# Weight pieces queued in POOL's order, and 16 unused elements ahead of the second layer's split weights

**Profiler page.** The page is one execution under the profiler, slowest core; times in us unless marked ns, Lnnn a source line. Parts: engine busy times, 40 slices in busy tenths (PEclk is TensorE's granted clock), DMA queues, the critical chain, the costliest instruction groups (busy, mean ns, idle before and its releaser), DMA issues. The chain is left out here.

```text
span 1004.3 us, 15484 instructions
## 1 busy us (share of the span) xinstructions
PE 951.4 (95%) x5224; PEld 851.7 (85%) x5224; DVE 670.2 (67%) x1132; ACT 375.2 (37%) x658; POOL 531.6 (53%) x401
## 2 busy tenths in 40 slices
PE   7989999999999999999999999999989998989998
PEld 5868878878888887788888889989889898989988
DVE  6866567656577556757755587757778666656666
ACT  4743435433444334333322234233423324223231
POOL 2444355534545554433333467575866758667671
PEclk9999999999999999999999999999999999989999
DMA  6613323233233222132222211212132121221212
GB/s 214 190 57 105 103 80 106 86 126 109 87 99 108 86 76 91 63 95 63 63 63 63 74 43 43 84 42 85 42 108 81 42 84 43 97 93 42 84 42 84
DMA packets 44354, 83.98 MB, mean 84 GB/s; under 512 B 5008, under 2 KB 6416, under 8 KB 44304
## 3 DMA queue, kind: packets, MB, share of 16 engines
q1 hardware_dynamic: 43872, 82.95, 26.1%
q10 hardware_dynamic: 432, 0.43, 0.2%
HBM read 78.64 MB, written 4.72 MB: 83 GB/s over the span
## 5 line engine op out<-in xcount | busy, mean ns | idle before, releaser
L400 POOL TENSOR_TENSOR w_lo<-raw_w,w_hi 128x512 fp32r<-128x512 f32 x168 | 222.2, 1343 | 300.8 <-ACT w_hi L849 300.8
L614 PE MATMUL bank<-x_hi,w_hi 128*128 128x384 f32 (+3 forms) x816 | 297.2, 364 | 24.6 <-POOL w_lo L426 19.2
L614 PE MATMUL bank<-x_hi,w_lo 128*128 128x384 f32 (+3 forms) x816 | 290.0, 355 | 0.0
L614 PE MATMUL bank<-x_lo,w_hi 128*128 128x384 f32 (+3 forms) x816 | 289.8, 355 | 0.0
L614 PEld LDWEIGHTS bank<-x_hi,w_hi 128*128 128x128 f32 x816 | 154.0, 189 | 48.5 <-issue 20.1
L614 PEld LDWEIGHTS bank<-x_hi,w_lo 128*128 128x128 f32 x816 | 154.0, 189 | 15.8
L614 PEld LDWEIGHTS bank<-x_lo,w_hi 128*128 128x128 f32 x816 | 154.3, 189 | 14.0
L614 PE MATMUL bank<-w_hi,w2o_hi 128*128 128x384 f32 x384 | 131.1, 341 | 7.4 <-DVE acc L1204 5.9
L614 PE MATMUL bank<-w_hi,w2o_lo 128*128 128x384 f32 x384 | 130.1, 339 | 0.0
L614 PE MATMUL bank<-w_lo,w2o_hi 128*128 128x384 f32 x384 | 130.1, 339 | 0.0
L1107 DVE TENSOR_TENSOR acc<-bank,acc 128x512 f32 (+2 forms) x220 | 128.2, 628 | 0.0
(11 more groups left out here) (78 smaller groups left out, 1396.6 us busy)
## 6 DMA issues: line engine op xcount, KB each, us to landing
raw_w<-weights SPq DMA_DIRECT2D x240, 256.0 KB, 2.9
q_sb<-qT SPq DMA_DIRECT2D x16, 288.0 KB, 3.2
k_sb<-kT SPq DMA_DIRECT2D x32, 144.0 KB, 3.7
v_sb<-v_local SPq DMA_DIRECT2D x8, 390.0 KB, 4.6
out<-acc SPq DMA_DIRECT2D x2, 1536.0 KB, 6.7
v_sb<-v_strided SPq DMA_DIRECT2D x8, 325.0 KB, 4.1
out<-acc SPq DMA_DIRECT2D x4, 384.0 KB, 2.5
mask_sb<-consts_bf ACTq DMA_DIRECT2D x1, 224.0 KB, 4.4
```

Source lines behind the costliest of these rows:

```text
L400: nc.gpsimd.tensor_tensor(lo, raw_w[:, i, :], hi.bitcast(F32), ALU.subtract).then_inc(w_split[i], 1)
L614: mm = nc.tensor.matmul(ps[:, 0:width], w[:, col:col + P], x, start=(first and p == 0), stop=(last and p == 2), skip_group_check=True)
```

**Timings so far.**

| | before |
|---|---|
| time, median of 3 runs | 1006.69 us (1005.9 to 1007.15) |
| profiled execution | 1006.14 us, span 1004.3 us |
| PE busy | 951.4 us (95%) |
| DVE busy | 670.2 us (67%) |
| POOL busy | 531.6 us (53%) |
| ACT busy | 375.2 us (37%) |
| mean granted TensorE clock | 0.993 |
| weight pieces loaded | 240 of 256 KB, median 2.9 us from issue to landing |

**Task.**

```python
x = attention(q, k, v)                       # 2304 tokens x 512
xn = x / rms(x) * rms_g
g = xn @ w_gate                              # 1536 hidden features
x = (g * sigmoid(g) * (xn @ w_val)) @ w_out
h = x @ w_in                                 # 2048 hidden features
r = np.maximum(h, 0.0)
out = (r * r) @ w_out2
```

**Change tried.** Pieces 0 and 1 of part n+1 are now queued ahead of pieces 2 and 3 of part n, all loops over parts are unrolled on SyncE, and the store of a finished pair stands behind the loads of its successor's second part. `pad_h`, a tensor that nothing reads or writes, has 16 more elements in each partition, so that `w2_hi`, `w2_lo`, `w2o_hi`, `w2o_lo`, `s_raw` and `u3_sb` lie 64 bytes higher.

```diff
@@ -182,7 +182,7 @@
         u2_sb = sb("u2_sb", [P, TB])
         pad_u = sb("pad_u", [P, 2 * BLK - 2 * TB])
         hid2 = sb("hid2", [P, 4, TB])
-        pad_h = sb("pad_h", [P, 6 * BLK - 4 * TB])
+        pad_h = sb("pad_h", [P, 6 * BLK - 4 * TB + 16])
         w2_hi = sb("w2_hi", [P, 2, 14 * P], F32R)
         w2_lo = sb("w2_lo", [P, 2, 14 * P], F32R)
         w2o_hi = sb("w2o_hi", [P, 2, 2, PIECE], F32R)
@@ -365,26 +365,26 @@
             with sp.Fori(3, PARTS1) as part:
                 load_part1(part, EARLY * PARTS1 + part)
 
-            def load_part2(n, part):
-
-                for i in range(PIECES2):
-                    if i < PIECES1 or not isinstance(n, int) or n:
+            def load_part2(n, pieces):
+
+                for i in pieces:
+                    if i < PIECES1 or n:
                         sp.wait_ge(w_split[i], sent2(i, n))
-                    sp.dma_start(raw_w[:, i, :], weights2[part, i]).then_inc(w_in[i], 16)
+                    sp.dma_start(raw_w[:, i, :], weights2[n % PARTS2, i]).then_inc(w_in[i], 16)
 
             def store(tokens, tiles, added):
                 sp.wait_ge(out_added, CREDIT + TILES1 + added)
                 sp.dma_start(out[:, tiles, tokens], acc[:, tiles, tokens]).then_inc(stored, 16)
 
-            load_part2(0, 0)
-            load_part2(1, 1)
-            for pair in range(PAIRS):
-                with sp.Fori(2, PARTS2) as part:
-                    load_part2(PARTS2 * pair + part, part)
-                if pair < PAIRS - 1:
-                    for part in range(2):
-                        load_part2(PARTS2 * (pair + 1) + part, part)
-                    store(slice(PAIR * pair, PAIR * (pair + 1)), slice(0, KC), TILES2 * PARTS2 * (pair + 1))
+            load_part2(0, range(PIECES2))
+            load_part2(1, (0, 1))
+            for n in range(1, STEPS2):
+                if n + 1 < STEPS2:
+                    load_part2(n + 1, (0, 1))
+                load_part2(n, (2, 3))
+                pair, part = divmod(n - 1, PARTS2)
+                if pair and part == 1:
+                    store(slice(PAIR * (pair - 1), PAIR * pair), slice(0, KC), TILES2 * PARTS2 * pair)
             for j in range(2):
                 for d in range(0, KC, 2):
                     store(slice(T - PAIR + TB * j, T - PAIR + TB * (j + 1)), slice(d, d + 2),
```

**Effect.** The edit hardly moved the run time (-0.41%).

| | before | changed |
|---|---|---|
| time, median | 1006.72 us (8 runs) | 1003.17 us (8 runs) |
| ratio | | 0.9959, 95% interval 0.9947 to 0.9972 |
| span of the profiled execution | 1004.3 us | 1001.7 us |
| PE busy | 951.4 us | 950.0 us |
| DVE busy | 670.2 us | 695.3 us |

The kernel became 0.4% faster, not 3.5%. VectorE's busy time rose by 25 us and POOL's by 15 us, although neither got an instruction more.

What follows compares the result with a forecast made beforehand. TensorE, nearly full in the second layer, was taken to wait on late POOL. 21 steps at 16.05 us save 32 us, two earlier steps 2 to 3, perhaps a little idle time: 35 us together, giving 971.5 us, between 964 and 982.

Steps and rivals of the forecast that it cites:

- POOL is late because its weights are late, and the new order ends that: Second layer: POOL idles 4.93 us a step until in pieces land; queued earlier, they let it go on without a gap.
- POOL's 12 us of work a step leave room, so the next limit is far: Second layer: POOL is busy for about 12 us of each step, so it does not become the limit.
- The danger that POOL and VectorE hold each other up: Moved addresses or POOL work falling on VectorE's stretch POOL's 12 us beyond 17.6 us a step: about 1012 us; slower 0.03.
- The steps fall to 16.05 us, 32 us for 21 of them: Second layer: 21 steps of 17.58 us each all fall to the 16.05 us of one step, saving 32 us.
- the 24.5 us of waits that the prediction named: Second layer, TensorE: 18.6 us in 16 waits for POOL's low halves, 5.9 us in two for a pair's first additions.
- Two to three microseconds more from the steps ahead of these: The two steps before the 21 steps of the second layer should give 2 to 3 us.
- The store of a pair moves behind the weights, which frees most of 5.9 us: Output store moves behind a step's weights, removing most of 5.9 us of waits for a token pair's first additions.
- The 16 elements are worth nothing: The 16 elements only move addresses; no row prices them, and they were given nothing.

**Why the prediction was wrong.**

**Main cause.** The new loading order took the wait for weights away, and POOL's subtractions then ran at the same time as VectorE's squares of the hidden values. The squares of 1152 columns went from 1.36 to 2.44 us and those of 384 columns from 0.92 to 1.64 us (medians), the additions behind them came late, and TensorE waited 22.7 us for its banks where it had waited 18.6 us for weights. Holding POOL's subtraction for the weight sums until the squares are done, with no other edit, took the changed kernel from 1003.17 to 968.31 us: that is the gain of about 35 us that the change had made possible and the collision had taken.

- *POOL is late because its weights are late, and the new order ends that.* Right. POOL's idle time ahead of the sums, 4.93 us in one step, was gone, and so were TensorE's waits for POOL after the first steps. The same hold on POOL added to the kernel before gave no gain (1013.0 against 1007.5 us), so the later 35 us rest on the new order as well as on the hold.
- *POOL's 12 us of work a step leave room, so the next limit is far.* This is the step that failed. Busy time of one engine was compared with the length of a step, and not with when VectorE works on what it shares with POOL. Before the change the loads arrived just as VectorE began the squares, and POOL's subtraction of 128x1024 for the weight sums started 6.4 us after the squares did (764.26 and 757.87 us). In the changed kernel it started 1.2 us ahead of them (757.28 and 758.46 us) and lay on them. The danger that POOL and VectorE hold each other up was named, but only for the case that POOL's work grew beyond a whole step of 17.6 us; it was enough that 1.6 us were lost on VectorE in front of one addition.
- *The steps fall to 16.05 us, 32 us for 21 of them.* As a size of what TensorE can do this was sound and even cautious: with the collision out of the way all 21 steps took 15.72 us. It rested on one step alone, the one right after the longest (21.58 us), and it is more than the 24.5 us of waits that the prediction named. A part of the rest is the clock: behind its two long waits the kernel before ran at a granted clock of 0.50 (744.6 to 747.9 and 885.5 to 891.0 us). In the changed kernel the 21 steps took 17.28 us on average, 19 of them 16.9 us and the two that lead into a new pair 20.5 us. 21 times 1.23 us is 26 us of the miss.
- *Two to three microseconds more from the steps ahead of these.* Wrong in sign. They became 3.2 us longer (18.0 us where one had been 14.8 us), with TensorE waiting for VectorE and with the squares at up to 2.56 us, and with a granted clock of 0.50 from 598 to 601 us, where the kernel before had 1.00. A further 0.6 us came from the untouched part ahead of the second layer.
- *The store of a pair moves behind the weights, which frees most of 5.9 us.* Right, and worth more than the waits alone: they fell from 5.9 to 1.9 us, and the two steps that held them from 20.71 and 21.58 us to 17.02 and 16.88 us, 8.4 us together, since the stretch at the lower clock behind each wait went too. But 5.5 us of it were lost again two steps earlier, where a new pair begins: those two steps grew from 17.7 to 20.5 us. There a subtraction for the next pair's tokens on VectorE, right ahead of the squares, was stretched from 0.95 to 2.2 us as well. TensorE waited 3.0 us, and behind the wait the granted clock was 0.50 (710.5 to 713.5 us), which by an estimate cost 1.7 us: 20.46 us less 3.00 and less the 15.72 us of a step without waits. With POOL held these steps took 15.72 us like the rest.
- *The 16 elements are worth nothing.* Right. Alone they gave a ratio of 1.0001 (0.9987 to 1.0015), and the new order without them took 1001.21 us, with the long squares at 2.47 us.

TensorE felt mostly the lateness of the additions, and not the stretched squares as such. An exchange of two pieces of VectorE's program in the changed kernel showed it: with the first four additions ahead of the short squares, the long squares still took 2.44 us, and the kernel took 978.11 us, 25 of the 35 us.

What the two engines share was not measured by itself. These instructions of VectorE read two inputs from SBUF, the engines' on-chip memory, and their time grew by about what POOL's running subtraction still had to go: squares that started at 758.46 us, while POOL's instruction ended at about 759.7 us, took 2.44 us, 1.08 us more than alone. It was so each time: in all 24 long squares of the changed kernel POOL had 0.96 to 1.35 us to go, and they took 0.81 to 1.21 us more than 1.36 us, always 0.14 us less (within 0.01 us) than what POOL had to go. With POOL held, 23 of 24 started while POOL did nothing, and took 1.36 us. The Trainium skill, page "SBUF — State Buffer", section "Who interferes with whom", says that an instruction of VectorE with two SBUF inputs and one of GpSimd that reads SBUF exclude each other for their whole length, and that the first to issue goes first. This trace agrees, to within 0.15 us.

The trace of the kernel before had the warning in it: 6 of its 24 long squares were stretched. In the second layer's first step POOL's subtraction for the weight sums ran from 586.66 to 589.07 us, and the squares that started meanwhile took 2.47 us, the short ones behind them 1.64 us:

```profile
587.81 2.47 DVE L1234 SCALAR_TENSOR_TENSOR hid<-hid 128x1152 f32<-128x1152 f32 x1
590.20 1.64 DVE L1237 TENSOR_TENSOR hid<-hid 128x384 f32<-128x384 f32 x1
```

**What to carry to other kernels.**

Before crediting an engine with its earlier start, lay its new window over the neighbours' timelines: here POOL had slack in time, but VectorE's two-input instructions did not have slack against POOL. Look at the least and greatest duration of each instruction on the path, since an instruction of one shape that takes 1.36 us and at times 2.47 us is telling what it collides with. When a wait is replaced by another of the same size, try first to hold the newly early engine back to the moment when it is needed; two lines did it here and were worth ten times what the change gave alone, and nothing without the change.

**What the runs showed of the hardware.**

The collision works both ways, and who started first was not held up. In the kernel before, squares that started at 757.87 us took 1.36 us, and POOL's sum of 128x256 that started 0.2 us behind them took 1.75 us, where it took 0.74 us undisturbed. POOL's subtraction of 128x512 takes 1.29 us where it is not disturbed, and a pair of them took 3.98 us beside VectorE's squares. VectorE's additions, with one input from PSUM and one from SBUF, took 1.94 us for four beside POOL's subtractions, both before and after the change: they were not stretched. Of the 168 in each trace the shortest took 0.54 us and the longest 0.56 us.
